# Recurrence inputs laid out before the launch, masks and identity as inputs, and a first carry that reads the loaded operands

**Profile.** The page is one execution under the profiler, slowest core; times in us unless marked ns, Lnnn a source line. Parts: engine busy times, 40 slices in busy tenths (PEclk is TensorE's granted clock), DMA queues, the critical chain, the costliest instruction groups (busy, mean ns, idle before and its releaser), DMA issues.

```text
span 702.0 us, 24886 instructions
## 1 busy us (share of the span) xinstructions
PE 654.4 (93%) x11476; PEld 627.4 (89%) x11476; DVE 395.9 (56%) x611; ACT 202.7 (29%) x366; POOL 100.9 (14%) x139
## 2 busy tenths in 40 slices
PE   5669869999999999999999999999999999999995
PEld 4668759999999999999899999999999999999994
DVE  3897276286666367177576367167577262262615
ACT  4212433324314222313304222313313222131312
POOL 6213441412102100211102100211202000000000
PEclk9765799999999999999999999999999999999998
DMA  9561463330400500040310500040000000000000
GB/s 196 104 156 49 115 134 95 71 68 3 91 27 2 114 1 25 12 84 2 70 48 3 113 2 24 3 92 3 2 26 2 25 0 23 2 1 23 1 23 23
DMA packets 111351, 32.67 MB, mean 47 GB/s; under 512 B 104080, under 2 KB 110224, under 8 KB 111248
## 3 DMA queue, kind: packets, MB, share of 16 engines
q1 hardware_dynamic: 107792, 26.37, 18.0%
q10 hardware_dynamic: 3456, 4.72, 1.9%
HBM read 26.35 MB, written 4.72 MB: 44 GB/s over the span
## 4 chain that ended last, share of the span: by engine, by line
PE 71%; DVE 16%; ACT 4%; issue 4%; POOL 2%; SPq 1%; DMA 0%; DVEq 0%; ACTq 0%; POOLq 0%
PE ps L753 68%; DVE gate L722 5%; DVE rk L589 4%; PE ps L775 3%; DVE at L646 2%; DVE hid L671 1%; ACT gate L554 1%; ACT x2s L471 1%; ACT hid L538 1%; DVE xf L699 1%; SPq L330 1%; ACT wp L471 1%; DVE xf L703 1%; POOL st L412 1%; DVE wp L589 1%
## 5 line engine op out<-in xcount | busy, mean ns | idle before, releaser
L753 PE MATMUL ps<-us,ch 128*128 128x256 f32 x1296 | 168.0, 284 | 2.8 <-DVE gate L589 1.5
L753 PE MATMUL ps<-hid,ch 128*128 128x256 f32 x1296 | 167.9, 283 | 0.0
L753 PEld LDWEIGHTS ps<-us,ch 128*128 128x128 f32 x1296 | 157.4, 188 | 6.4 <-DVE gate L589 2.2
L753 PEld LDWEIGHTS ps<-hid,ch 128*128 128x128 f32 x1296 | 157.6, 188 | 1.3
L671 DVE SCALAR_TENSOR_TENSOR hid<-ps,hid 128x512 fp32r<-128x512 f32 x72 | 49.8, 691 | 130.7 <-ACT hid L538 130.3
L753 PEld LDWEIGHTS ps<-rk 48*64 48x64 f32 x3840 | 71.8, 152 | 25.0 <-issue 20.6
L753 PE MATMUL ps<-rk 48*64 48x32 f32 x3840 | 77.5, 235 | 16.9 <-DVE rk L589 15.3
L589 DVE TENSOR_TENSOR rk<-rk,wp 112x1024 f32<-112x1024 f32 x60 | 77.1, 1284 | 21.9 <-PE ps L753 21.5
L538 ACT ACTIVATE hid<-ps 128x512 fp32r<-128x512 f32 x72 | 42.9, 596 | 152.2 <-PE ps L753 152.2
L722 DVE SCALAR_TENSOR_TENSOR gate<-xf,cw,gate 128x256 f32<-128x256 f32 x144 | 74.8, 567 | 4.4 <-ACT gate L554 3.4
L412 POOL TENSOR_TENSOR st<-st,wp 112x192 f32<-112x192 f32 x40 | 23.0, 574 | 190.0 <-ACT ds L471 187.5
(11 more groups left out here) (74 smaller groups left out, 624.3 us busy)
## 6 DMA issues: line engine op xcount, KB each, us to landing
nat<-in_r_dram SPq DMA_DIRECT2D x24, 192.0 KB, 3.4
nat<-in_k_dram SPq DMA_DIRECT2D x24, 192.0 KB, 3.8
nat<-in_w_dram SPq DMA_DIRECT2D x24, 192.0 KB, 3.8
vs<-in_v_dram SPq DMA_DIRECT2D x96, 48.0 KB, 2.5
out_dram<-gate ACTq DMA_DIRECT2D x24, 192.0 KB, 2.0
gate<-in_moe_w_ch_dram SPq DMA_DIRECT2D x6, 384.0 KB, 3.7
xf<-in_moe_w_ch_dram SPq DMA_DIRECT2D x6, 384.0 KB, 3.4
gate<-in_moe_w_tok_dram SPq DMA_DIRECT2D x2, 384.0 KB, 4.5
```

What stands on the lines that cost most here:

```text
L753: return nc.tensor.matmul(out, lhsT, rhs, start=start, stop=stop, skip_group_check=True, **kw)
```

**Old kernel.**

- median of three executions (lowest, highest): 704.89 us (704.1, 707.83)
- profiled execution's own time: 703.72 us
- its span: 702.0 us
- busy PE, PEld: 654.4 us (93%), 627.4 us (89%)
- busy DVE, ACT, POOL: 395.9 us (56%), 202.7 us (29%), 100.9 us (14%)
- chain of waits, by engine: PE 71%, DVE 16%, ACT 4%, issue 4%, POOL 2%, SPq 1%
- HBM read, written: 26.35 MB, 4.72 MB

**Reference program.**

```python
def _attn_ref(r, k, v, w, u) -> np.ndarray:
    B, H, S, D = r.shape          # 4, 8, 768, 48
    state = np.zeros((B, H, D, D), dtype=np.float32)
    y = np.zeros_like(r)
    for t in range(S):
        kt, vt, rt, wt = (k[:, :, t], v[:, :, t], r[:, :, t], w[:, :, t])
        cur = np.einsum('bhd,bhe->bhde', u[None] * kt, vt)
        y[:, :, t] = np.einsum('bhd,bhde->bhe', rt, state + cur)
        state = wt[:, :, :, None] * state + np.einsum('bhd,bhe->bhde', kt, vt)
    return y.astype(np.float32)
...
    xt = x.transpose(0, 2, 1)                        # token mixing, then channel mixing
    h = np.maximum(xt @ w_tok1, 0.0) @ w_tok2        # 768 -> 256 -> 768
    u = x + h.transpose(0, 2, 1)
    h2 = np.maximum(u @ w_ch1, 0.0) @ w_ch2          # 384 -> 1536 -> 384
    return (u + h2).astype(np.float32)
...
    for k in range(K):                               # causal convolution, 5 taps
        gate_pre += conv_w[k][None, None, :] * xp[:, k:k + S, :]
    gate = 1.0 / (1.0 + np.exp(-gate_pre))
    return (gate * (x @ w_val) @ w_out).astype(np.float32)
```

**Patch.** The host part of the kernel hands r and k over as one array per super unit with head dimensions as rows (each row 2,048 values, with zero rows between the two heads of a pair), w and v likewise in the order in which they are used, and the masks, the identity and the convolution weights as ready arrays. The stages R, K and W with their transposes and copies go; stage F copies every second column into L1's operands on ScalarE and weighs the others on GpSimd. Four landing buffers take the super units in turn. A load of r, k and w is issued, after a wait for the last readers of its buffer, two super units ahead. The first carry now works in place on the loaded operands, after F's copy, and stands at W, before L1 in the order. The lists of words are put in a new order; two of their new lines are shown.

```diff
+    F:0 W:0 L1:0 F:1 W:1 w:0 L2:0 L1:1 w:1 L2:1 L4:0 F:2 L4:1 W:2 L8:0 L8:1 L16:0 L1:2 L2:2 w:2 w:3 L4:2 L32:0
...
+    L8:0 U.0.0 L16:0 C1.0.0 L32:0 w:14 C1.0.1 T:0 w:15 w:16 C2.0.0 D:0 F:1 C1.0.2 W:1 C2.0.1 C1.0.3 w:17 C2.0.2
...
-PAIR_STAGES = ("R", "K", "W") + tuple(f"L{m}" for m in LEVELS) + ("T", "D", "A")
+PAIR_STAGES = tuple(f"L{m}" for m in LEVELS) + ("T", "D", "A")
...
 
+
+def landing(s):
+
+    return {0: 2, 1: 0, 2: 3, 3: 1}.get(s, s % 2)
+
+
+def landed_before(s):
+
+    return {0: None, 1: None, 2: None, 3: None, 4: 1}.get(s, s - 2)
+
+
+def landings(s):
+
+    return 1 if s < 4 else s // 2 if s % 2 == 0 else (s - 1) // 2
+
...
+            return rk, own("w", PH * CH), own("wp", PH * CH), own("at", PH * CH), fk
+
+        rk_next, w_next = sb("rk_next", [P, 2 * PH * CH]), sb("w_next", [P, PH * CH])
...
+        rk_sides = [homes[0][0], rk_next, homes[1][0], homes[2][0]]
+        w_sides = [homes[0][1], w_next, homes[1][1], homes[2][1]]
...
         def decays(s, m):
 
-            return w_sides[home(s)][0:RD, W_AT[m]:W_AT[m] + PH * CH // m]
-
-        nat_in = {x: [sem(f"{x}_in{i}") for i in range(2)] for x in "RKW"}
+            if m == 1:
+                return w_sides[landing(s)][0:RD, :]
+            return wp_sides[home(s)][0:RD, W_AT[m]:W_AT[m] + PH * CH // m]
+
+        rk_in = [sem(f"rk_in{i}") for i in range(4)]
+        decay_in = [sem(f"decay_in{i}") for i in range(4)]
...
@@ -319,29 +327,22 @@
 
         @block.sync
         def _(sp):
-            def load_nat(s):
...
-                        sp.dma_start(nat[side][:, n, odd, :].rearrange("p (h e) -> p h e", h=H)[:, :, 0:D],
-                                     rows[:, odd]).then_inc(nat_in[x][side], 16)
+                at, before = landing(s), landed_before(s)
+                if before is not None:
+                    sp.wait_ge(y_done, 4 * (before + 1))
+                    sp.wait_ge(kt_done, 4 * (before + 1))
+                    sp.wait_ge(next_done[1], before + 1)
+                sp.dma_start(rk_sides[at][0:RD, :], rk[b, i]).then_inc(rk_in[at], 16)
+                sp.dma_start(w_sides[at][0:RD, :], w[b, i]).then_inc(decay_in[at], 16)
 
             def load_v(s):
 
                 b, i = divmod(s, SUPERS)
                 need(sp, y_done, 4 * (s - 1))
...
+                sp.dma_start(vs[:, s % 2, :, :].rearrange("p h d -> p (h d)"), v[b, i]).then_inc(v_in[s % 2], 16)
...
-            load_nat(0)
-            sp.wait_ge(zero_done, 1)
-            for par in range(2):
-                sp.dma_start(ut[par * CH:par * CH + D, :], u[par:H:2, :].rearrange("h d -> d h"),
-                             allow_slow_non_contiguous=True).then_inc(u_in, 16)
-            load_nat(1)
+            sp.dma_start(ut[0:RD, :], u).then_inc(u_in, 16)
+            load_rkw(0)
+            sp.dma_start(own_masks[:, :], mask_d).then_inc(mask_in, 16)
+            sp.dma_start(ident[:, :], ident_d).then_inc(ident_in, 16)
+            load_rkw(1)
             load_weight(0)
+            load_rkw(2)
+            load_v(0)
             load_weight(1)
+            load_v(1)
+            sp.dma_start(cw[:, :, :].rearrange("p d t -> p (d t)"), conv_d).then_inc(cw_in, 16)
+            load_rkw(3)
...
+                elif kind == "att" and name == "B":
+                    if n == 1:
+                        load_rkw(4)
+                    elif 3 <= n < NS - 2:
+                        load_rkw(n + 2)
+                    if n + 2 < NS:
+                        load_v(n + 2)
...
             def weigh(s):
 
-                pool.wait_ge(turned_sb["R"], 2 * (s + 1))
-                pool.wait_ge(turned_sb["K"], 2 * (s + 1))
-                plain, first = rk_sides[home(s)][0:RD, 0:1], first_rk[home(s)][0:RD, 0:1]
+                pool.wait_ge(rk_in[landing(s)], 16 * landings(s))
+                need(pool, ds_done, 4 * tenant(s))
+                plain, first = rk_sides[landing(s)][0:RD, 0:1], first_rk[home(s)][0:RD, 0:1]
                 steps = [[PH * CH + 1, 2], [QS * CH, PAIRS], [2, SU // 2]]
                 scale = bass.AP(ut.tensor, ut.offset, [[ut.ap[0][0], RD], [0, 2], [1, PAIRS], [0, SU // 2]])
                 nc.gpsimd.tensor_tensor(bass.AP(first.tensor, first.offset, [list(first.ap[0])] + steps),
...
-            nc.gpsimd.memset(ident[:, :], 0.0).then_inc(const_tmp, 1)
-            mask_f = {}
-            mask_cols = ds[:, :, :, :].rearrange("p q a d -> p (q a d)")[:, 0:2 * CH]
-            nc.gpsimd.memset(mask_cols, 1.0).then_inc(const_tmp, 1)
-            pool.wait_ge(const_tmp, 2)
-            nc.gpsimd.affine_select(out=ident[:, :], in_=ident[:, :], pattern=[[-1, P]], base=0,
-                                    channel_multiplier=1, compare_op=ALU.not_equal, fill=1.0).then_inc(ident_done, 1)
-            steps = 2
...
-            pool.wait_ge(mask_done, 2 * len(LEVELS))
-            pool.wait_ge(u_in, 32)
+            pool.wait_ge(u_in, 16)
             for kind, n, name in PROGRAM:
                 if kind == "weight":
                     split_weight(n)
-                elif kind == "att" and name == "L1":
+                elif kind == "att" and name == "F":
                     weigh(n)
-                elif kind == "att" and name == "W" and n == 1:
-                    pool.wait_ge(turned["W"], 2)
-                    nc.gpsimd.memset(at_sides[2], 0.0).then_inc(late_zero, 1)
                 elif kind == "att" and name == "D":
                     states(n)
...
-            def turned_out(s, x):
...
-                need(act, next_done[1], tenant(s))
-                if x == "W":
-                    out = (decays(s, 1), decays(s, 1))
-                elif x == "R":
-                    need(act, y_done, 4 * tenant(s))
-                    out = (r_sides[home(s)][0:RD, :], first_r[home(s)][0:RD, :])
-                else:
-                    need(act, kt_done, 4 * tenant(s))
-                    out = (first_k[home(s)][0:RD, :], k_sides[home(s)][0:RD, :])
-                for odd in range(2):
-                    copy(out[odd].rearrange("p (n o) -> p n o", o=2)[:, :, odd], ps[0:RD, bank + odd, :])\
-                        .then_inc(turned_sb[x], 1)
+            def first_operands(s):
+
+                act.wait_ge(rk_in[landing(s)], 16 * landings(s))
+                need(act, ds_done, 4 * tenant(s))
+                steps = [[PH * CH - 1, 2], [2, PH * CH // 2]]
+                plain, first = rk_sides[landing(s)][0:RD, 1:2], first_rk[home(s)][0:RD, 1:2]
+                copy(bass.AP(first.tensor, first.offset, [list(first.ap[0])] + steps),
+                     bass.AP(plain.tensor, plain.offset, [list(plain.ap[0])] + steps)).then_inc(plain_done, 1)
...
-                second = r_sides[home(s)][0:RD, m:m + 1]
+                second = r_sides[landing(s)][0:RD, m:m + 1]
                 steps = [[PH * CH - m, 2], [2 * m, blocks], [1, m]]
                 both = bass.AP(second.tensor, second.offset, [list(second.ap[0])] + steps)
-                source = both
-                if m == 1:
-                    second = first_r[home(s)][0:RD, m:m + 1]
-                    source = bass.AP(second.tensor, second.offset, [list(second.ap[0])] + steps)
                 decay = decays(s, m).rearrange("p (n two) -> p two n", two=2).unsqueeze(3)\
                     .to_broadcast([RD, 2, blocks, m])
-                dve.wait_ge(lev_done[m], 4 * (s + 1))
-                if m > 1:
+                if m == 1:
+                    dve.wait_ge(rk_in[landing(s)], 16 * landings(s))
+                    dve.wait_ge(plain_done, s + 1)
+                else:
+                    dve.wait_ge(lev_done[m], 4 * (s + 1))
                     dve.wait_ge(decay_done[m], s + 1)
-                mul(both, source, decay).then_inc(next_done[m], 1)
+                mul(both, both, decay).then_inc(next_done[m], 1)
 
             def into_a(s, name):
 
                 bank = bank_of(s, name)
                 if name == "L1":
-                    if s == 2:
-                        dve.wait_ge(late_zero, 1)
+                    dve.wait_ge(lev_done[1], 4 * (s + 1))
...
+                        dve.wait_ge(mask_in, 16)
                         dve.wait_ge(zero_done, ZEROS)
                     need(dve, y_done, 4 * tenant(s))
                     out = at_sides[home(s)].rearrange("p (w h) t -> p w (h t)", w=2)
-                    src, may = ps[:, bank:bank + 2, :], mask_pair[:, :]
+                    src, may = ps[:, bank:bank + 2, :], mask_pair
                 else:
                     m = int(name[1:])
...
-                elif name == "L1":
                     carry(s, 1)
                     join_decays(s, 4)
+                elif name == "L1":
                     into_a(s, "L1")
                 elif name[0] == "L":
...
-            def turn_in(s, x):
-
-                bank, side = bank_of(s, x), nat_side(s)
-                pe.wait_ge(nat_in[x][side], 32 * (1 if s < 2 else s))
-                for p in range(PAIRS):
-                    for odd in range(2):
```

(90 more changed lines are left out.)

108 lines of the change are left out of this document (30 added, 78 removed).

**Predicted.** From about 120 us TensorE was taken as the limit, before that a chain of loads, transposes and DVE work. Gains of 25.3 + 3.2 + 5 + 2.3 = 35.8 us, less 3 us, made 672 us, between 663 and 681 us.

**Outcome.** New time over old: 0.9574, so faster.

The changed kernel takes 674.33 us (median of four, 673.71 to 677.14) against 704.52 us before (704.1 to 707.83). The ratio is 0.9574, with a 95% interval of 0.9538 to 0.9611: 30 us faster. The profiled execution took 673.79 us, its span is 671.6 us.

A forecast was written before the change was run, and what follows sets the result against it.

The forecast's parts named there:

- The step on the trips: Super units 4 to 11, TensorE the limit: 192 transposes at 0.132 us each go, with no idle time before them, 25.3 us.
- short waits between the levels: TensorE between levels: transposes filled its time waiting for carries, so short waits should show; 3 us given back.
- The step on the prologue: Start and prologue, a chain of loads, transposes and DVE work: gains of 3.2, 5 and 2.3 us.
- super unit 3's transposes: Late in the prologue: 24 transposes at the same price of 0.132 us each, worth 3.2 us as an estimate.
- a start with one load with long rows: Start of super unit 0: first r and k in one load, only stage F between it and L1; 5 us.
- a transpose of w and its copies: Later in the start's chain: these, 1.10 and 1.17 us, lie on the chain and go; 2.3 us.
- most other transposes there hide behind VectorE: Prologue: most other transposes hide behind DVE, busy 26.86 of 30 us, which keeps its carries and merges; no gain summed.
- The reason given for the 5 us: L1 of super unit 0 begins at 13.71 us, behind a load landing at 10.6 us and 3.0 us of transposes.
- moves that work and doesn't remove it: Prologue, DVE: the earlier first carry shifts its work without removing any; no gain summed.
- The strongest way to the other side: Loads of r, k, w land late behind their buffer's last readers: 5 us stall in eight super units, 712 us; slower 0.02.

**Why the prediction was right, and where its terms were off.**

The forecast was 672 us, with 663 to 681 us as its range; measured were 674.3 us. The main cause is the one it named: TensorE bounds the kernel, and the transposes' time on TensorE left. With 24 transposes per super unit put back on TensorE alone, read by nobody, the changed kernel took 703.9 us, 29.6 us more and a ratio of 0.9972 to the kernel before. Laid-out loads, ready masks and the copies gone from ScalarE therefore bring little by themselves. How little is known to about 2 us only: the transposes put back turned the identity, which lands late, and level 1 began 2.3 us later with them than in the kernel before.

The step on the trips said that 192 transposes at 0.132 us are worth 25.3 us, less 3 us of short waits between the levels. The three trips got shorter by 19.6 us (473.5 to 453.9 us). TensorE's busy time in them fell by 22.8 us, 2.5 less than the price, and its idle time rose by 3.1 us. So the size of the waits was right and their place was wrong. TensorE's waits for the carries in the trips fell from 2.8 to 0.7 us. New are 3.0 us of waits for which the profile shows no releaser, and 4.8 us at the products with the value weights, in the third tile of the first two trips, where only 0.5 of 3.2 us was gained in each. These products waited twice 1.2 us for VectorE to free their banks: the first time behind ten taps of the convolution (7.65 us), the second time behind the first carry and two more taps. Eight transposes ahead of them had hidden that. With the low part of one hidden group moved ahead of the last taps, and the carry moved behind, the wait was gone and the tile's step fell from 60.3 to 58.4 us.

The step on the prologue added 3.2 us for super unit 3's transposes, 5 us for a start with one load with long rows, and 2.3 us for a transpose of w and its copies, 10.5 us in all, and held that most other transposes there hide behind VectorE. It met the size (111.6 to 101.45 us, 10.15 us) by other means, and that is luck. TensorE's idle time in the prologue didn't fall (31.5 and 32.2 us), so nothing was gained in waits, and the transposes weren't hidden in sum: its busy time fell by 10.8 us. The 96 transposes had taken 14.7 us, and without them the products of the levels took 5.7 us longer (41.5 instead of 35.8 us), since they ran at the lower rate more of the time (the last section has the rates). With the transposes back in the prologue alone, it was 9.8 us longer. The reason given for the 5 us was wrong as well. The load at 10.6 us before was the r of super unit 1, and the 3.0 us of transposes behind it were 24 that the old order put ahead of the first level, which doesn't need them. The r and k of super unit 0 land no earlier now (they are ready at about 7.2 us; before, TensorE began to turn them at 4.5 us).

What the forecast left out is the order of work. It took the price of a transpose as if removing it was enough. With the transposes gone but the old order of words kept, the kernel took 690.05 us: 17.4 us gained over the same kernel with transposes put back (707.5 us), not 30. TensorE's idle time in the trips rose from 4.9 to 14.3 us there. The new order gave the other 15.7 us. It is hardly better in itself: with the transposes in place it was worth 3.6 us (707.5 to 703.9 us). So the 30 us are the transposes and an order that fits what is left, and neither gives them alone. The forecast came out because the change brought a new order along, which I hadn't priced; in this too it was lucky.

Its remaining steps held. It said that the earlier first carry "moves that work and doesn't remove it": with the carry late again the kernel took 674.2 us. The strongest way to the other side was loads that land late behind the last readers of their buffer, at 712 us. It didn't happen: no wait of TensorE for a load of r, k or w shows in the trips. Holding the later loads back at the start gained nothing either (675.9 us).

**What to carry to other kernels.**

Here instructions taken from the bounding engine were worth their busy time only where nothing waited behind them; look, at each place from which one goes, at what the next instruction needs and who delivers it. In this kernel that was 17 us with the old order and 30 us with an order that fits the new work, so price a removal together with the reordering, and test the two apart. In a hand-ordered program, an operation that frees a buffer for the bounding engine should stand ahead of long work on its own engine, as with the taps here. And when a forecast's sum comes out, compare busy and idle time by stretch all the same: the prologue's 10 us were forecast as waits in large part and came as busy time.

**What the runs showed of the hardware.**

In the first 60 us of the changed kernel the row of the granted clock doesn't agree with the rate. A group of 64 products of 48x64 takes 1.16 us in the trips, at a granted clock of 1.00 (2.4 GHz). The first such group takes 1.99 us at 9.91 us, where the row says 1.00 too, and right behind 40 transposes, in the kernel before, it takes 1.16 us. From the changed kernel, the first instructions of TensorE and one from trip 1:

```profile
9.91 1.99 PE L697 MATMUL ps<-fk 48*64 48x64 f32 x64 [9.91 <-DMA ident<-in_ident_dram]
11.68 1.88 PE L697 MATMUL ps<-rk 48*64 48x32 f32 x64
...
220.09 1.16 PE L697 MATMUL ps<-fk 48*64 48x64 f32 x64
```

And from the kernel before:

```profile
10.63 3.08 PE L775 MATMUL ps<-ident,nat 128*112 128x128 f32 x24 [2.39 <-DMA nat<-in_r_dram]
13.65 1.16 PE L753 MATMUL ps<-fk 48*64 48x64 f32 x64
```

The kernel with matmuls of zeros at its start has the same group at a granted clock of 0.50, the lower level (1.2 GHz), and there it takes 1.99 us, at 42.67 us. So the engine that had been idle until 9.91 us ran at the rate of the lower level, and the one that had done 40 transposes ran at that of the upper. The transposes themselves show it: put back, the first 24 took 4.29 us and the next 24 took 2.83 us. The Trainium skill, page TensorE: Matmul & The Clock Gate, Part 1, says that the throttled state is the default and that activity releases it; the rates here agree, the row of the granted clock up to the first fall that it shows doesn't (1.00 until 60 us in the changed kernel). How the row comes about isn't shown. Before two kernels are compared by their granted clock, compare the time of the same group of products in both.

A float32 matmul that isn't a transpose stands as two records (56 matmuls as 112) and took 0.27 us for 128x128 by 128x112, against 0.12 to 0.18 us for a transpose of the same shape. And two profiles of the same kernel had prologues of 101.45 and 100.4 us, with trips within 0.2 us of each other: most of the 1.5 us between their spans lay in the prologue, where TensorE is idle for about a third of the time.
